# Second tile of a fused attention and MoE kernel: order of the key split, the low out weights and the out product

**Trace summary.** One profiled execution on the slowest core, in us unless ns is written; L12 is line 12 of the kernel. 1 busy time (PEld: TensorE's weight loads), 2 busy tenths in 40 slices (PEclk: granted clock), 3 DMA queues, 4 the chain that ended last, 5 costly groups with the idle time before them and its releaser, 6 DMA issues.

```text
span 838.5 us, 16749 instructions
## 1 busy us (share of the span) xinstructions
PE 807.7 (96%) x5091; PEld 682.9 (81%) x5092; DVE 487.7 (58%) x1592; ACT 440.4 (53%) x1034; POOL 431.4 (51%) x585
## 2 busy tenths in 40 slices
PE   7879999999999999999999999999999999999995
PEld 5669888888888888888888878888788888888884
DVE  6697787888778888778886662324424232322120
ACT  6765666665556666556655534445636342532221
POOL 7866885777758777588863613040714030310000
PEclk7999999999999999999999999999999999999999
DMA  9522223222232322223114786263837161011110
GB/s 337 213 81 65 90 99 110 96 77 78 77 101 90 120 84 77 86 77 97 57 39 147 254 263 192 65 205 136 277 102 228 52 232 40 25 50 38 44 38 22
DMA packets 38256, 95.64 MB, mean 114 GB/s; under 512 B 4909, under 2 KB 6957, under 8 KB 38192
## 3 DMA queue, kind: packets, MB, share of 16 engines
q1 hardware_dynamic: 30000, 74.88, 27.0%
q0 software_dynamic: 4160, 12.61, 3.9%
q10 hardware_dynamic: 4032, 7.37, 3.0%
HBM read 80.14 MB, written 15.76 MB: 114 GB/s over the span
## 4 chain that ended last, share of the span: by engine, by line
PE 85%; DVE 5%; ACT 3%; POOL 3%; issue 2%; DMA 1%; ACTq 0%; POOLq 0%; SPq 0%; DVEq 0%
PE HB L1788 17%; PE XB L1636 16%; PE HB L1607 15%; PE bank L1811 13%; PE bank L1817 6%; PE bank L1545 3%; PE bank L1797 3%; PE bank L1567 2%; PE bank L1569 2%; PE bank L1530 2%; PE bank L1531 2%; PE HB L1653 2%; DVE LTl L1144 2%; PE bank L1770 1%; ACT LTh L793 1%
## 5 line engine op out<-in xcount | busy, mean ns | idle before, releaser
L648 POOL DMA_INDIRECT out<-yr,ids x28 | 28.4, 1013 | 212.0 <-ACT yr L967 203.7
L731 ACT ACTIVATE prob<-prob,nmax 128x260 f32<-128x260 f32 (+1 forms) x192 | 93.3, 489 | 58.0 <-DVE nmax L1063 57.9
L1409 DVE TENSOR_TENSOR hTl<-bank,hTh 128x512 fp32r<-128x512 f32 x54 | 36.7, 690 | 138.9 <-ACT hTh L961 136.1
L638 POOL TENSOR_TENSOR WL<-est,WH 128x1024 fp32r<-128x1024 f32 x24 | 58.5, 2467 | 56.3 <-ACT WH L843 56.2
L533 POOL TENSOR_SCALAR prob<-prob,rinv 128x132 f32<-128x132 f32 (+1 forms) x188 | 69.0, 379 | 34.9 <-DVE rinv L1082 24.7
L529 POOL TENSOR_TENSOR prob<-prob 128x256 f32<-128x256 f32 x80 | 59.7, 746 | 52.3 <-ACT prob L731 51.8
L955 ACT ACTIVATE hbuf<-HB 128x512 f32<-128x512 f32 x54 | 32.2, 597 | 83.1 <-PE HB L1788 83.1
L1237 DVE TENSOR_TENSOR WL<-est,WH 128x1024 fp32r<-128x1024 f32 x40 | 49.7, 1276 | 44.6 <-ACT WH L843 44.4
L1063 DVE CUSTOM_DVE_ANT_0 prob<-bank,mask 128x260 f32<-128x260 f32 (+1 forms) x192 | 70.0, 401 | 3.5 <-PE bank L1531 2.6
L843 ACT CAST WH<-est 128x1024 fp32r<-128x1024 f32 x64 | 63.2, 1045 | 15.0 <-issue 12.9
L967 ACT ACTIVATE yr<-bank,gates 128x512 f32 (+1 forms) x28 | 19.3, 688 | 95.5 <-PE bank L1817 95.4
(11 more groups left out here) (207 smaller groups left out, 2044.0 us busy)
## 6 DMA issues: line engine op xcount, KB each, us to landing
est<-w SPq DMA_DIRECT2D x64, 512.0 KB, 4.8
kraw<-kT SPq DMA_DIRECT2D x24, 528.0 KB, 3.7
qraw<-qT SPq DMA_DIRECT2D x24, 512.0 KB, 4.6
xs<-routed ACTq DMA_DIRECT2D x28, 257.0 KB, 2.8
vt<-v SPq DMA_DIRECT2D x24, 256.0 KB, 2.6
routed<-padrow SPq DMA_DIRECT2D x8, 257.0 KB, 4.1
wst<-w_in SPq DMA_DIRECT2D x4, 512.0 KB, 7.0
parked<-w_outT SPq DMA_DIRECT2D x4, 512.0 KB, 9.1
```

The costliest lines, as they stand in the source:

```text
L731: act.activation(prob[:, h, scored(a)], prob[:, h, scored(a)], ACT.Exp, bias=nmax[:, h:h + 1], scale=-1.0, accum_out=esum[:, h, 0:1]).then ...
```

**Old kernel.**

- median of 3 runs: 840.92 us (840.71 to 841.0)
- profiled execution: 840.17 us, span 838.5 us
- TensorE busy: 807.7 us, 96% of the span
- VectorE, ScalarE, GpSimd busy: 487.7, 440.4, 431.4 us
- share of TensorE in the chain that ended last: 85%
- mean granted clock: 0.987

**Task.**

```python
# attention: B=4, H=8, S=768, D=64; sinks 4, window 128; then the first MoE block
scores = np.matmul(q, k.transpose(0, 1, 3, 2)) / np.sqrt(D)
scores = np.where(is_sink | in_window, scores, -1e9)
a = np.exp(scores - scores.max(-1, keepdims=True))
a = a / (a.sum(-1, keepdims=True) + 1e-9)
x = (a @ v)                                   # to (3072, 512)

h = x @ w_in                                  # (3072, 1024)
e = np.exp(h - h.max(-1, keepdims=True))
solu = h * (e / (e.sum(-1, keepdims=True) + 1e-9))
ln = (solu - solu.mean(-1, keepdims=True)) / np.sqrt(var + 1e-6) * g_ln
x = ln @ w_out                                # (3072, 512)

# second MoE block: top 1 of 8 experts by x @ w_gate, then
ye = np.maximum(xe @ w1[e], 0.0) @ w2[e]
out[mask] = gate_w[mask, None] * ye
```

**Patch.** Everything changed is in the call with t = 1, except on GpSimd, where the line moved stands in code that all calls share but has an effect only where `i` is given, which is at t = 1 alone. GpSimd makes the low part of the keys of tile 3 ahead of the four divisions of tile 2 instead of ahead of the last one; ScalarE makes their high part ahead of the first exponentials. VectorE masks the second pair of heads ahead of `out_low(1)` instead of behind it. The out product of tile 0 takes the steps with high weights (hh and lh) of both column halves first, 32 steps, and then the low ones (hl) of both; other tiles keep their order.

```diff
--- before.py
+++ after.py
@@ -585,11 +585,11 @@
                 if att:
                     if not lone(t + 1):
                         v_differ(t + 1, 1 - par)
+                    if i is not None:
+                        split_low(t + 2, par, i)
                     normalise(t + 1, 0)
                     normalise(t + 1, 1)
                     normalise(t + 1, 2)
-                    if i is not None:
-                        split_low(t + 2, par, i)
                     normalise(t + 1, 3)
                     copy_sinks(t + 1)
                 if moe:
@@ -844,6 +844,8 @@
 
             def iteration(t, par, i, att, moe, row, ahead=None):
 
+                if t == 1:
+                    split_k_high(t + 2, par, i)
                 if att:
                     exps(t + 1, 0)
                 if t == 1:
@@ -851,9 +853,7 @@
                 if row and moe:
                     move_row(t - 2, par)
                 if att:
-                    if t == 1:
-                        split_k_high(t + 2, par, i)
-                    elif ahead is not None:
+                    if t > 1 and ahead is not None:
                         split_k_high(t + 3, 1 - par, ahead)
                     exps(t + 1, 1)
                 if row and moe:
@@ -1250,10 +1250,10 @@
                     invert(t + 1, 0)
                 if row and moe:
                     choose(t - 2)
+                if att:
+                    mask_scores(t + 1, 1, at)
                 if t == 1:
                     out_low(1)
-                if att:
-                    mask_scores(t + 1, 1, at)
                 if moe:
                     half_max(t, 0)
                 if t == 1:
@@ -1611,10 +1611,11 @@
 
 
             M2 = [(n, k, c) for n in (1, 0) for k in ("hh", "lh", "hl") for c in range(FC)]
+            M2_FIRST = sorted(M2, key=lambda step: step[1] == "hl")
 
             def m2(m, first, end):
                 for at in range(first, end):
-                    n, k, c = M2[at]
+                    n, k, c = (M2 if m > 0 else M2_FIRST)[at]
                     if at == 0:
                         if m == 0:
 
@@ -1628,10 +1629,10 @@
                     if at == len(M2) // 2 and m > 0:
 
                         pe.wait_ge(pos_step, POS_STEPS * m)
-                    if at == 2 * FC and m == 0:
-                        pe.wait_ge(wp_low, FC)
-                    if at in range(2 * FC, 3 * FC) and m == 0:
-                        pe.wait_ge(wo_low, at - 2 * FC + 1)
+                    if m == 0 and (n, k) == (1, "hl"):
+                        if c == 0:
+                            pe.wait_ge(wp_low, FC)
+                        pe.wait_ge(wo_low, c + 1)
                     x, w = (LTl if k == "lh" else LTh), (WOL if k == "hl" else WOH)
                     op = pe.matmul(XB[:, n, 0:XH], x[:, P * c:P * c + P], w[:, c, n * XH:n * XH + XH],
                                    start=(k, c) == ("hh", 0), stop=(k, c) == ("hl", FC - 1))
```

**Effect.** Change in run time: -0.34%.

| | before | after |
|---|---|---|
| median | 840.92 us | 837.73 us (9 runs each) |
| ratio to before | | 0.9966, 95% interval [0.9956, 0.9977] |
| profiled execution, its span | 840.17, 838.5 us | 837.32, 835.6 us |
| TensorE busy | 807.7 us | 805.8 us |

The kernel is 3.2 us faster by the medians, and the spans differ by 2.9 us. The first lines answer to the earlier trace rows: TensorE's timeline of the changed kernel, 48 to 66 us.

The account below looks back on a forecast made before the run. The prediction took TensorE to bound the kernel: 3.2 us less at the out product's end, minus 0.5 us for a new slow clock stretch, gives 840.9 - 2.7 = 838.2 us, range 837.1 to 840.0.

Parts of the forecast that it names:

- Why the low part was slow: VectorE's last low part of the out weights took 3.58 us under GpSimd's key split, against 1.41 us before it.
- masked-score wait: TensorE's 1.03 us wait for masked scores goes, but the next flip still needs VectorE's second inverse, its work unchanged.
- start of the out product: On TensorE, the out product still starts at 53.07 us, as before the change.
- The wait of 1.3 us at the second flip: TensorE ends 36 steps at about 57.4 us; the second flip waits about 1.3 us and ends near 59.3.
- The 0.5 us taken off for the low clock: 0.5 us taken off the gain for a new slow clock stretch after the wait at the second flip.
- The sum: The out product's last twelve steps end at 60.8 us against 64.06: 3.2 us less, 2.7 after the 0.5 taken off.
- The rival, a slower kernel through delayed divisions: GpSimd's early split delays all divisions and slows the low part by 2.2 us: about 842.5 us; slower 0.04.

**Why the prediction was right, and where its steps missed.**

**The main cause.** GpSimd's key split no longer runs beside VectorE's last two low parts of the out weights, so these take 1.41 us instead of 3.58. Behind them come VectorE's last inverse, `keep_prev`, which empties the bank that TensorE's second flip (the second half of the transposes of probabilities) writes, and GpSimd's last division. All three come about 2 us earlier: from VectorE's first masking of the pass to the start of `keep_prev` it took 15.20 us before and 13.06 us after. With the key split alone moved, and masking and product order as before, the kernel took 838.42 us at a ratio of 0.9965 [0.9951, 0.9979]; the whole change has 0.9966 [0.9956, 0.9977]. With the whole change except the split it was at 1.0010 [1.0001, 1.0019], no faster than before. With the split made early and once more at the old place one low part took 2.96 us instead of 0.75, the chain was back at 15.29 us, and the ratio was 0.9984 [0.9975, 0.9993].

**Why the low part was slow: right, and sharper than foretold.** The prediction held that the last low part was slow because the split ran beside it. A low part has two full SBUF operands, and so has the split. In the kernel before, the low part that began before the split took 0.75 us; the next, of the same size, took 2.91 us and ended 0.55 us after the split did. With the split made twice the distance was 0.56 us, and with the split moved alone, where its end met an earlier low part, 0.56 us again. That fits one engine blocked until the other's instruction is over, and not two engines at half speed each. The Trainium skill, page "SBUF — State Buffer", section "Who interferes with whom", says that a VectorE instruction with two SBUF inputs contends with a GpSimd instruction that reads SBUF, and that the one issued later waits for the whole of the other; this trace agrees (0.75 against 2.91 us). Where the split now runs (45.11 to 47.92 us) VectorE has, once a low part has ended at 45.58 us, masking, which reads PSUM beside the mask, and a subtraction that reads PSUM and one SBUF tile, and they aren't slowed. This is VectorE's timeline of the changed kernel under the split:

```profile
45.50 0.41 DVE L1063 CUSTOM_DVE_ANT_0 prob<-bank,mask 128x260 f32<-128x260 f32 x1
...
46.20 0.68 DVE L1144 TENSOR_TENSOR LTl<-HB,LTh 128x512 fp32r<-128x512 f32 x1
...
47.43 0.43 DVE L1063 CUSTOM_DVE_ANT_0 prob<-bank,mask 128x260 f32<-128x260 f32 x1
```

With no split beside them these were 0.42, 0.68 and 0.42 us in the kernel before.

**Removing the masked-score wait gives nothing: right as to the start of the out product.** The prediction held that the 1.03 us for which TensorE waited for masked scores would be paid again further on, since VectorE's second inverse, which the first flip needs, is behind the same work. It was: the wait in the first flip grew from 0.37 to 1.80 us. Earlier masking and new order together added nothing that the times can tell from zero on top of the moved split (0.9966 against 0.9965; the intervals leave room for some 1 us either way). With the stands filled in both, so that the clock stays up, the whole change except the split is at 0.9988 [0.9979, 0.9997] and the kernel before at 0.9992 [0.9983, 1.0001], on one chip. The traces show one small gain of the masking that the prediction didn't have: it comes between the moved split and the next pair of low parts. With the split moved alone its end fell on that pair, which took 2.24 us instead of 1.80, and VectorE's chain was 13.42 us instead of 13.06. The two reorderings were not tried one by one.

**The start of the out product: 0.8 us too early.** The prediction kept the start of the out product at 53.07 us; it was 53.87. Of this 0.37 us is the pass's later start in that trace (first score product at 43.17 instead of 42.80). The rest is the clock: the score products behind the first flip took 0.97 us instead of 0.56. One stand of 1.80 us took the place of two of 1.03 and 0.37 us, and the granted clock fell, to a mean of 0.72 from 53 to 59 us. The prediction had expected a fall only after the second flip's wait.

**The wait of 1.3 us at the second flip: missing.** The prediction had TensorE done with the first 36 of the 48 steps of the out product at 57.4 us, and waiting 1.3 us for the second flip. TensorE came there at 59.33 us, slowed by the low clock, and found everything ready. With seven idle products put where TensorE stood in the first flip the clock stayed full, the 36 steps ended 1.4 us sooner, and the forecast wait appeared, 1.33 us. The flip started 0.10 us after the end of `keep_prev` with the low clock (59.23 to 59.33 us) and 0.06 us after it without (59.34 to 59.40), so VectorE's chain sets it, and TensorE coming sooner gains next to nothing. That TensorE, without the forecast wait, came just when the chain was done, is luck of this case. The prediction named the division as what releases it; by the trace of that filled kernel it is `keep_prev`, the VectorE instruction right behind the last inverse, so the chain was right and its last link was not.

**The 0.5 us taken off for the low clock: a wrong charge.** The prediction took 0.5 us off its gain for a new slow stretch behind the second flip. A slow stretch did come, but ahead of that flip, where TensorE would have waited for VectorE's chain anyway. It cost some 0.04 us by the traces, and nothing that the times could tell: 837.85 us, ratio 0.9956 [0.9943, 0.9970], without it, 837.73 us, ratio 0.9966 [0.9956, 0.9977], with it. Behind the second flip TensorE itself sets the pace, and there a low clock costs time: in the change without the split, filling the stand of 3.54 us ahead of that flip took 2.0 us off the time (842.25 to 840.25; 1.9 us by the ratios). In the kernel before the slow stretch lay across the flip, and flip and last twelve steps took 2.74 us; they take 1.91 us now. Filling the stand of 2.45 us that the kernel before had brought them to 1.93 us, and the time from 841.04 to 840.56 us, though its interval reaches 1.

**The sum.** Forecast: 3.2 us less at the end of the out product, 2.7 after the charge. Measured in the profile: the pass, from TensorE's first score product of tile 2 to its first in product of that tile, fell from 25.55 to 22.42 us. That is 2.36 us up to the second flip's start (18.52 to 16.16 us after the first score product) and 0.77 us behind it. Of the 2.36 us, VectorE's chain is 2.14 us; the rest is that in the kernel before TensorE, at the low clock, came to the flip 0.31 us after `keep_prev` had ended, and now 0.10 us after it. The timed difference is 3.2 us by the medians, as much as the sum without the wrong charge of 0.5, and 2.9 us by the ratio and by the spans. So about 2.1 us of the gain is the low part itself, and some 0.8 us is the full clock behind the flip. The rest of the program ran as before, so the gain reached the end: the next in product started 2.76 us earlier, the last instruction ended 2.9 us earlier.

**The rival, a slower kernel through delayed divisions, did not happen.** It held that the split, ahead of all divisions, would delay them and would slow the low part beside it by 2.2 us, for 842.5 us in all, a figure that it didn't work out. The split delayed the first merge on GpSimd (46.78 to 47.88 us, 0.37 us of that the later start of the pass), but the second division still waited 1.17 us for VectorE's inverse, so the queue on GpSimd had room. A collision of the moved split with a low part did occur, in the kernel with the split moved alone, but only with its end: 0.44 us for the pair.

**To carry to other kernels.**

Before a wait is covered by reordering its reader, look at why its producer is slow: an instruction with two SBUF inputs beside a long GpSimd instruction that reads SBUF should be moved apart from it, under work that reads PSUM. A wait removed from an engine that is held by another's chain comes back further on. Two short stands joined into one can lower TensorE's clock: here stands of 1.03 and 0.37 us left it at 1.00, and one of 1.80 us was followed by a mean of 0.72. What that clock costs depends on whether TensorE or another engine is waited for right behind it.

**What the runs showed of the hardware that was not expected.**

- The granted clock was low after single stands of TensorE of 1.80 us (changed kernel), 1.82 us (split made twice), 2.45 us (before) and 3.54 us (without the split). It showed no fall after stands of 1.03 and 0.37 us (before), 1.33 us (first stand filled), 1.44 us (split moved alone) or 1.54 us (without the split, at its first flip). The length alone doesn't decide: in the kernel with the split made twice a stand of 2.02 us, with a slow stretch shortly ahead of it, was followed by 1.00.
- Earlier masking and high products first, without the split, made the kernel slower by little (ratio 1.0010 [1.0001, 1.0019]) though no work was added: TensorE reached the same release sooner and stood 3.54 us in one piece, and its clock was a mean 0.52 from 64 to 68 us, where TensorE was the pace.
- GpSimd is slowed too. A key split begun while a low part ran took 2.81 to 2.92 us, and 2.42 us with none beside it. Two divisions of 132 columns took 1.47 us beside low parts of the out weights and 0.72 us otherwise.
